# Four attention tiles ahead of the dense layers, eight inside the steps of the first dense block

## The diff under test

Four tiles go through ahead of the dense layer. Tile t of the other eight has its transposes and values in dense step t - 3 and its scores two tiles earlier: the transposes of the first group stand behind the hidden matmuls, those of the second group between the two halves of the outputs, then the values and the scores of tile t + 2. These tiles use banks 6 and 7 alone. Queries and keys of a tile come in one transfer from one queue, and weight units are loaded between the tiles. The low part of unit 0 is split on GpSimd. Unit u is split two steps ahead of its use, not three. The attention slots and probT move to the end of the weight ring and the units wait for them by a function of place (not shown). The warming matmuls become 8 and 3 of 512 columns in place of 32 and 24 of 128.

```diff
+    FIRST = 4
+    BEHIND = FIRST - 1
...
-    AHEAD = 3
+    AHEAD = 2
...
-    WARM_FIRST, WARM_SECOND = 32, 24
+    WARM_FIRST, WARM_SECOND = 8, 3
...
+    UNIT_0_PARTS = {FIRST - 2: (0,), FIRST - 1: (1, 2, 3)}
...
-            side = xT_bank[0] if PARTS[t][0][1] < NBL and x0 else score_bank[t % 2]
+            if t < FIRST:
+                side = bank[6] if PARTS[t][0][1] < NBL and x0 else score_bank[t % 2]
+            else:
+                side = bank[6] if t == FIRST else bank[7]
             return side[:, x0 * OWN:x1 * OWN].rearrange("p (x k) -> p x k", k=OWN)
+
+        pT_at = lambda t, g: pT_bank[t % 2][g] if t < FIRST else bank[7]
+        xT_at = lambda t: xT_bank[t % 2] if t < FIRST else bank[6]
...
-        def load_keys(act, t):
-            n = t % NSLOT
-            if t >= NSLOT:
-                act.wait_ge(s_score, NG * (t - NSLOT + 1))
-            act.dma_start(tile_in[n][:, Q_IN:QK], attn_in[t, :, Q_IN:QK]).then_inc(s_k[n], 16)
...
+            return u == 0 or u >= U0 + LAST_LEAD and u % 2 == 1
...
+                load_queries_keys(t)
             load_values(0)
-            unit = 0
-            for t in range(LEAD, NT + 2):
-                if t < NT:
-                    load_queries(t)
-                if t == CONST_AT:
-                    sp.dma_start(w_gate[:, :, :], w_gate_in).then_inc(s_const_in, 16)
-                    sp.dma_start(const[:, :], const_in).then_inc(s_const_in, 16)
-                if t >= UNITS_FROM:
-                    load_unit(unit)
-                    unit += 1
-                load_values(t - 2)
+            load_queries_keys(LEAD)
+            load_unit(0)
+            for t in range(1, FIRST):
+                load_values(t)
+            load_queries_keys(FIRST)
+            load_unit(1)
+            load_queries_keys(FIRST + 1)
+            unit = 2
+            for t in range(FIRST, NT):
+                load_unit(unit)
+                unit += 1
+                load_values(t)
+                if t + 2 < NT:
+                    load_queries_keys(t + 2)
+            sp.dma_start(w_gate[:, :, :], w_gate_in).then_inc(s_const_in, 16)
+            sp.dma_start(const[:, :], const_in).then_inc(s_const_in, 16)
...
             for t in range(NT):
                 normalise(t)
+                if t in UNIT_0_PARTS:
+                    split_lo(pool, 0, POOL_PARTS, UNIT_0_PARTS[t])
...
-            for t in range(NSLOT):
-                load_keys(act, t)
-            for t in range(-2, NT + 1):
-                if 1 <= t <= NT and t != NT - 3:
+            exps(0)
+            exps(1)
+            for t in range(FIRST):
+                if t:
                     x_high(t - 1)
-                if 0 <= t < NT:
-                    copy_pT(t)
-                if t == NT - 3:
-                    x_high(t - 1)
-                if t + 2 < NT:
+                for g in range(NG):
+                    copy_pT(t, g)
+                if t + 2 < FIRST:
                     exps(t + 2)
-                    if t + 2 + NSLOT < NT:
-                        load_keys(act, t + 2 + NSLOT)
-                elif t == NT - 1:
-                    g_high(0)
-                if t == NT - 4:
+                if t == 1:
                     split_hi(act, 0)
-                if t in split_in_slot:
-                    split_hi(act, split_in_slot[t])
-                if t == NT - 2:
-                    tanh(0)
+            x_high(FIRST - 1)
+            split_hi(act, 1)
+            exps(FIRST)
...
-                if i:
-                    tanh(i)
-                    g_high(i)
+                t = i + BEHIND
+                tanh(i)
+                if FIRST <= t < NT:
+                    copy_pT(t, 0)
+                g_high(i)
+                if FIRST <= t < NT:
+                    copy_pT(t, 1)
+                    if t + 1 < NT:
+                        exps(t + 1)
                 for u in splits_in_step.get(i, []):
                     split_hi(act, u)
+                if FIRST <= t < NT:
+                    x_high(t)
...
+            inverse(1)
             less_max(2, 0)
-            for t in range(NT + 1):
-                if t + 1 < NT - 1:
-                    inverse(t + 1)
-                if t == NT - 1:
-                    gated(0)
-                if t >= 1:
-                    x_low(t - 1)
-                if t + LEAD < NT:
-                    maximum(t + LEAD, 0)
-                    less_max(t + LEAD, 0)
-                if t == NT - 3:
-                    split_lo(dve, 0)
-                    inverse(NT - 1)
-                elif t == NT - 1:
-                    g_low(0)
-                if t in split_in_slot:
-                    split_lo(dve, split_in_slot[t])
+            maximum(3, 0)
+            inverse(2)
+            less_max(3, 0)
+            x_low(0)
+            inverse(3)
+            for t in range(1, FIRST):
+                x_low(t)
+            maximum(FIRST, 0)
+            less_max(FIRST, 0)
+            split_lo(dve, 1)
+            inverse(FIRST)
...
             for i in range(STEPS):
-                if i:
-                    gated(i)
-                    g_low(i)
+                t = i + BEHIND
+                gated(i)
+                g_low(i)
                 for u in splits_in_step.get(i, []):
                     split_lo(dve, u)
+                if FIRST <= t < NT:
+                    if t + 1 < NT:
+                        inverse(t + 1)
+                    x_low(t)
+                if FIRST < t + 2 < NT:
+                    maximum(t + 2, 0)
+                    less_max(t + 2, 0)
...
-                pe.wait_ge(s_q[n], 16 * (t // NSLOT + 1))
-                pe.wait_ge(s_k[n], 16 * (t // NSLOT + 1))
-                if t >= 2:
+                pe.wait_ge(s_qk[n], 16 * (t // NSLOT + 1))
+                if 2 <= t < FIRST:
                     pe.wait_ge(s_sub, parts_done(t - 2))
+                elif FIRST <= t < FIRST + 2:
+                    pe.wait_ge(s_xlo, t - 1)
+                elif t >= FIRST + 2:
+                    pe.wait_ge(s_pTa, NG * (t - 1))
                 for x0, x1 in GROUPS:
                     dst = part_scores(t, x0, x1)
                     for x in range(x0, x1):
...
                                              tile_in[n][side, k0:k0 + OWN], start=True, stop=True)
                     last.then_inc(s_score, 1)
 
-            def transposes(t):
-                if t >= 2:
-                    pe.wait_ge(s_pTa, NG * (t - 1))
-                for g, (x0, x1) in enumerate(GROUPS):
-                    pe.wait_ge(s_norm, NG * t + g + 1)
-                    for x in range(x0, x1):
-                        last = pe.transpose(pT_bank[t % 2][g][0:KEYS, (x - x0) * P:(x - x0 + 1) * P],
-                                            window_weights(t, x), ident[:, :])
-                    last.then_inc(s_pT, 1)
+            def transposes(t, g):
+                x0, x1 = GROUPS[g]
+                pe.wait_ge(s_norm, NG * t + g + 1)
+                if 2 <= t < FIRST:
+                    pe.wait_ge(s_pTa, NG * (t - 2) + g + 1)
+                elif t >= FIRST and g:
+                    pe.wait_ge(s_pTa, NG * t + g)
+                elif FIRST <= t < NT - 1:
+                    pe.wait_ge(s_sub, parts_done(t + 1))
+                elif t == NT - 1:
+                    pe.wait_ge(s_pTa, NG * t)
+                for x in range(x0, x1):
+                    last = pe.transpose(pT_at(t, g)[0:KEYS, (x - x0) * P:(x - x0 + 1) * P],
+                                        window_weights(t, x), ident[:, :])
+                last.then_inc(s_pT, 1)
...
                 pe.wait_ge(s_v[n], 16 * (t // NSLOT + 1))
-                if t >= 2:
+                if 2 <= t < FIRST:
                     pe.wait_ge(s_xlo, t - 1)
+                elif t == FIRST:
+                    pe.wait_ge(s_sub, parts_done(t))
+                elif t > FIRST:
+                    pe.wait_ge(s_xlo, t)
...
-            def outputs(i, banks, own_hi, own_lo, width, f, nf):
+            def outputs(i, banks, own_hi, own_lo, width, f, nf, some=None):
...
-                for j in range(tiles):
+                for j in range(tiles) if some is None else some:
...
                 if i == 0:
-                    pe.wait_ge(s_pTa, NG * NT)
-                elif i == 1:
-                    pe.wait_ge(s_xlo, NT)
+                    pe.wait_ge(s_pTa, NG * FIRST)
...
-                    pe.matmul(bank[7][:, 0:P], ones[:, :], ones[:, :], start=True, stop=True)
+                    pe.matmul(bank[7][:, :], ones[:, :], ones[:, :].rearrange("p (a q) -> p a q", a=1)
+                              .to_broadcast([P, 4, P]), start=True, stop=True)
 
             pe.wait_ge(s_pool_c, 1)
             keep_warm(WARM_FIRST)
...
                 scores(t)
             keep_warm(WARM_SECOND)
             pe.wait_ge(s_pool_c, 4)
-            for t in range(NT):
-                transposes(t)
-                if t == NT - 3:
-                    values(NT - 4)
```

(114 more changed lines are left out.)

## What the kernel has to compute

```python
for c in range(nc):                       # attention, chunk by chunk
    scores = scale * q_c @ k_full.T       # 32 queries x 64 keys (8 memory + 16 + 32 + 8)
    a = exp(scores - max); a = a / (sum(a) + 1e-9)
    out[c] = a @ v_full
h = x @ w_in                              # dense, 1536 x 512 @ 512 x 2048
x = (h * sigmoid(1.702 * h)) @ w_out      # 1536 x 2048 @ 2048 x 512
e = argmax(x @ w_gate)                    # experts, gate_w = softmax at e
out = gate_w * (relu(x @ w1[e]) @ w2[e])  # for tokens within the expert's capacity
```

## The kernel as it stood

| | before |
|---|---|
| median time | 521.79 us |
| range of 3 runs | 521.29 to 523.21 us |
| the profiled execution's own time | 522.06 us |
| span of the profile | 520.3 us |
| TensorE (PE) busy | 494.5 us, 95% |
| VectorE (DVE) / ScalarE (ACT) / GpSimd (POOL) busy | 312.9 / 219.8 / 161.1 us |
| mean granted TensorE clock | 0.981 |

### Profiler output for the unedited kernel

How to read it: one execution, slowest core, us unless ns; L and a number is a source line. 1 busy time by engine, 2 the same in 40 slices (tenths; PEclk the granted TensorE clock), 3 DMA queues, 4 the chain that set the end, 5 groups by cost and what they waited for, 6 DMA issues and landing times.

```text
span 520.3 us, 9477 instructions
## 1 busy us (share of the span) xinstructions
PE 494.5 (95%) x3576; PEld 412.7 (79%) x3576; DVE 312.9 (60%) x678; ACT 219.8 (42%) x384; POOL 161.1 (31%) x186
## 2 busy tenths in 40 slices
PE   5978899999999999999999999999999999999993
PEld 4866788888888888788888878788988788888882
DVE  3566564444336777423677787874567878738750
ACT  2446463343331221222221356522357867837620
POOL 2223200000000000110000007426237999999942
PEclk9789899999999999999999999999999999999997
DMA  8899569920020000020232226313786996966100
GB/s 283 246 242 287 204 226 337 287 82 0 1 81 1 1 2 0 6 76 0 83 117 85 81 82 209 117 43 123 243 294 213 359 355 223 353 245 221 45 27 32
DMA packets 28446, 76.92 MB, mean 148 GB/s; under 512 B 5471, under 2 KB 5471, under 8 KB 28128
## 3 DMA queue, kind: packets, MB, share of 16 engines
q1 hardware_dynamic: 22656, 65.64, 38.5%
q0 software_dynamic: 4000, 6.32, 3.4%
q10 hardware_dynamic: 1728, 4.13, 2.5%
HBM read 62.92 MB, written 19.96 MB: 159 GB/s over the span
## 4 chain that ended last, share of the span: by engine, by line
PE 87%; issue 4%; DVE 3%; ACT 2%; DMA 2%; ACTq 0%; POOL 0%; POOLq 0%; DVEq 0%
PE bank L1298 9%; PE bank L1300 9%; PE bank L1299 9%; PE bank L1342 8%; PE bank L1343 8%; PE bank L1344 8%; PE bank L1311 7%; PE bank L1568 3%; PE bank L1313 3%; PE bank L1274 3%; PE bank L1570 2%; PE bank L1572 2%; PE bank L1571 2%; PE bank L1289 2%; PE bank L1264 2%
## 5 line engine op out<-in xcount | busy, mean ns | idle before, releaser
L540 POOL DMA_INDIRECT dispatched_rows<-rows,slot_idx x12 | 12.9, 1071 | 262.2 <-DVE slot_idx L1037 259.5
L383 POOL TENSOR_TENSOR w_lo<-raw,w_hi 128x256 fp32r<-128x256 f32 x100 | 88.8, 921 | 9.9 <-ACT w_hi L367 9.8
L628 ACT ACTIVATE g<-bank 128x512 f32<-128x512 f32 x48 | 28.7, 599 | 128.6 <-PE bank L1300 128.5
L367 ACT ACTIVATE w_hi<-raw 128x1024 fp32r<-128x1024 f32 x80 | 82.0, 1050 | 0.0
L383 DVE TENSOR_TENSOR w_lo<-raw,w_hi 128x1024 fp32r<-128x1024 f32 (+1 forms) x61 | 71.9, 1188 | 8.1 <-ACT w_hi L367 8.0
L1298 PE MATMUL bank<-x_hi,w_hi 128*128 128x512 f32 x192 | 76.1, 396 | 0.7 <-DVE w_lo L383 0.7
L1342 PE MATMUL bank<-w_hi,g_hi 128*128 128x512 f32 x192 | 76.0, 396 | 0.0
L1343 PE MATMUL bank<-w_lo,g_hi 128*128 128x512 f32 x192 | 75.8, 395 | 0.0
L1344 PE MATMUL bank<-w_hi,g_lo 128*128 128x512 f32 x192 | 75.8, 395 | 0.0
L1300 PE MATMUL bank<-x_hi,w_lo 128*128 128x512 f32 x192 | 75.6, 394 | 0.0
L1299 PE MATMUL bank<-x_lo,w_hi 128*128 128x512 f32 x192 | 75.4, 393 | 0.0
(11 more groups left out here) (154 smaller groups left out, 837.6 us busy)
## 6 DMA issues: line engine op xcount, KB each, us to landing
raw<-expert_units SPq DMA_DIRECT2D x64, 512.0 KB, 6.3
raw<-dense_units SPq DMA_DIRECT2D x16, 512.0 KB, 7.1
dispatched_rows<-empty SPq DMA_DIRECT2D x26, 257.0 KB, 11.7
slot_rows<-dispatched_rows SPq DMA_DIRECT2D x26, 257.0 KB, 3.3
tile_in<-attention_tiles SPq DMA_DIRECT2D x12, 384.0 KB, 6.6
tile_in<-attention_tiles ACTq DMA_DIRECT2D x12, 336.0 KB, 7.3
tile_in<-attention_tiles SPq DMA_DIRECT2D x12, 256.0 KB, 6.7
gate_rows<-gate_rows SPq DMA_DIRECT2D x2, 1024.0 KB, 5.2
```

The source lines that it names most:

```text
L367: act.activation(w_hi[u % RING][:, :], raw[u % RING][:, :], ACT.Copy).then_inc(s_whi, 1)
L383: last = engine.tensor_tensor(w_lo[u % RING][:, part], raw[u % RING][:, part], w_hi[u % RING][:, part].bitcast(F32), ALU.subtract)
```

## On the chip

| | before | changed |
|---|---|---|
| median, 4 runs each | 522.5 us | 516.8 us |
| range | 521.29 to 523.68 | 515.47 to 517.33 |
| the profiled execution's own time | 522.06 us | 517.33 us |
| span of the profile | 520.3 us | 515.6 us |
| mean granted clock | 0.981 | 0.986 |

What follows compares the result with a forecast made beforehand. The prediction took arriving data, not TensorE, to bound the kernel ahead of the dense layers. Loss falls from 18.8 to 10.6 us, a gain of 8.2 us: 521.8 - 8.2 = 513.6 us, range 509.5 to 517.8.

Steps and rivals of the forecast that it cites:

- TensorE is not what bounds the stretch ahead of the dense layers: Ahead of the dense layers, arriving data bounds: DMA full at 303 GB/s from 10 to 15 us, TensorE working 1.66 us.
- TensorE waits there for arriving tiles: Ahead of the dense layers, waits for tiles were named as part of the 18.8 us lost, without their own size.
- The loss before: Kernel before, up to 70 us: 70 - 40.0 - 11.2 = 18.8 us lost to tile waits, warming matmuls and low clock.
- 0.4 us for each dense matmul: Up to 70 us, 28 dense matmuls at about 0.4 us each make 11.2 us of TensorE work.
- a tile costs 3.33 us: Per tile at full clock: scores 1.10, transposes 1.08, values 1.15 us, 3.33 in all; twelve make 40.0 us.
- The first dense matmul, forecast for 25 us: Changed kernel, start of dense work: last values end near 23 us, splitting x puts this matmul at about 25 us.
- no hand-over inside the steps: In steps with a tile, 2.4 to 4.8 us of dense matmuls cover copies of 0.6 us, so no wait.
- the loss left over: Changed kernel, ahead of step 0: 14.4 us of work by about 25 us, so 10.6 us stay lost.
- The way to the other side: Eight steps, scores on one bank: each waits over 1 us, clock falls; 12 us, 525.5 us; chance slower 0.05.

## Review

### Why the gain was forecast rightly and its terms weren't

The main cause of the measured gain of 5.7 us (1.1%; 4.66 us between the two profiled executions at dense step 9): TensorE gets its instructions in blocks of 256, and while the transfers fill all DMA engines a block can come late, so that TensorE stops in the middle of a group of matmuls whose operands are there, with a stretch at the lower clock behind the longer stops. The kernel before, with twelve tiles in a row, meets five such stops, 10.0 us; the changed one, with four tiles ahead of the dense steps, meets three, 5.2 us.

With the tile loads past the fourth taken out and the weight units held, the form before reaches step 9 after 103.23 us in place of 113.88, 10.65 us earlier; the changed form after 106.07 in place of 109.22, 3.15 us earlier. Without the traffic the changed form is the slower one by 2.84 us. So the changed kernel's lead of 4.66 us is there only with the traffic. (10.65 - 3.15 - 2.84 = 4.66 follows from the four times and is no check of them; either quiet form still has one stop, 3.08 and 2.57 us, while the first loads run.)

Three things in the traces tie the stops to late instructions. First, the places: of all instructions of TensorE, weight loads and semaphore instructions included, 449, 1217, 1473, 1985 and 2241 lie ahead of the five stops of the kernel before. The eight traces of this case have 27 such stops, and each comes after 449 plus a multiple of 256 instructions. Second, each block of 256 has one packet of 16,384 bytes on the instruction queue. In the kernel before those of the five late blocks landed at 12.70, 28.41, 34.22, 44.75 and 51.69 us, and TensorE went on at 14.14, 29.64, 35.59, 46.39 and 53.25. Each of the 27 stops ends 1.2 to 1.7 us after such a packet has landed. Third, the start of the packet. Ahead of the last four stops before it began 1.8, 3.4, 3.0 and 4.2 us after TensorE had begun the block ahead; in the same kernel without the traffic the seven packets from 21.6 us on began 0.1 to 1.1 us after that, and none of their blocks has a stop. The packets themselves took 0.9 to 1.4 us either way, so what grows is the time before they begin. Tiles in a row use up a block in 3.4 to 4.2 us at full clock (without the traffic, 25 to 44 us). The dense steps of the changed kernel that hold a tile take about 8 us for one, and so they forgive a packet that begins 4 us after the block ahead.

That TensorE is not what bounds the stretch ahead of the dense layers, and that the gain lies there, was right. That TensorE waits there for arriving tiles was mostly wrong: waits for tiles are 2.5 us before, against 10.0 us of stops that no data explains. The forecast read full DMA engines beside an idle TensorE as a wait for data. The very stretch that it went by, 10 to 15 us with 1.66 us of work, has 3.34 us of idle time, and all of it is the first stop, from 10.80 to 14.14 us; the list of waits, which says "issue", would have told it apart.

The loss before, put at 18.8 us up to 70 us, rested on 0.4 us for each dense matmul. This term was mis-sized: a dense matmul lasts 0.40 us in the rows, but the next one starts 0.23 us after the start of the first. A plain dense step of 24 takes 5.55 us, not 9.5. Two rows of the changed kernel's step 7 show it:

```profile
85.31 0.40 PE L1378 MATMUL bank<-w_lo,g_hi 128*128 128x512 f32 x1
85.54 0.40 PE L1379 MATMUL bank<-w_hi,g_lo 128*128 128x512 f32 x1
```

The 28 dense matmuls by 70 us were 6.5 us of work and not 11.2, so the loss was about 4.7 us larger than forecast by this term alone. The Trainium skill, "Perfetto Trace Analysis", section "Summary: the profiler window per engine type", has TensorE's window end at an estimated end. These rows fit that: each is given 0.40 us, though the next starts 0.23 us after it.

That a tile costs 3.33 us was close: inside a step it costs 3.22 (8.77 - 5.55). It too was a sum of durations that overlap; ahead of the steps one tile starts 3.12 us after the other at full clock (24.21 and 27.33 us).

The first dense matmul, forecast for 25 us, came at 30.07. Here the forecast had no term for the stops, and this is the step that failed most. Two stops of 2.38 and 2.67 us stood ahead of it, 5.05 us in all, and dense step 0 then began at the lower clock, its matmuls 0.63 us long. With the transfers held back until the scores of tile 4 were done, the second stop went, the first dense matmul came at 27.70 us, and the kernel took 515.13 us.

That no hand-over inside the steps (scores to softmax, transposes to copy) makes TensorE wait was right from step 2 on: TensorE is busy 10.00 of 10 us from 50 to 60 us at full clock. In step 1 it waits 1.96 us for the softmax of tile 5. Step 0 has no outputs of its own, 2.8 us of matmuls and no more, and on VectorE the maximum of tile 5 stands behind the activation of step 0 and the split of a weight unit, which ends at 38.89 us.

```profile
37.66 1.23 DVE L391 TENSOR_TENSOR w_lo<-raw,w_hi 128x1024 fp32r<-128x1024 f32 x1 [0.26 <-ACT w_hi L375]
...
39.80 0.69 DVE L892 TENSOR_TENSOR less<-bank,neg_max 128x512 f32<-128x512 f32 x1
...
40.64 0.62 PE L1305 MATMUL bank<-ident,prob 128*96 128x128 f32 x4 [1.96 <-DVE less L892]
```

So the loss left over was 20.6 us and not 10.6 (to step 9), and the loss before 25.3 and not 18.8 (to 70 us): both terms were too small, by 10.0 and by 6.5 us, and most of the error went out in their difference, which was luck. The gain came out at 5.7 us for 8.2 forecast, and 516.8 us for 513.6.

The way to the other side, 12 us of waits and low clock in the eight steps, didn't come true (513.6 + 12 is 525.6 us, not 525.5). A real one stood elsewhere: with eight tiles ahead and four inside, and the rest of the change kept but for a later load and split of the first weight unit, the kernel took 523.3 us, 0.3% slower than before, with 10.7 us of stops.

What stays open: no trace here records when a block of instructions is asked for, so what its packet waits behind before it begins is inferred from the runs without traffic. Nor is a moved tile safe by itself: with eight tiles ahead two of the five stops, 2.56 and 2.07 us, fell inside the dense steps. Their packets began 4.7 and 10.1 us after the block ahead, and why the second took so long isn't known. How the gain divides between the move and the other parts isn't settled either: with all twelve tiles ahead and the rest of the change kept, again but for the first weight unit, the median was 519.28 us, but between 515.6 and 522.5, and the one trace of it is of an execution of 522.22 us.

### What to carry to other kernels

Small matmuls in a row use up instructions fast, and while the DMA engines are full the next block can come late: look for idle TensorE marked "issue" in the middle of a group before calling a stretch bound by data. Count TensorE's instructions between two such stops: a multiple of 256 gives them away. Two cures are seen here: put the small matmuls between large ones, or let the transfers run dry ahead of the place where the next stop is due, which took away a stop of 2.67 us (515.13 us for 516.8, a difference of medians that the intervals don't yet settle). Price a run of matmuls by the distance of their starts, and never by the mean duration of one.

### What the runs showed of the hardware

The stops last 0.2 to 3.6 us and come only after 449 plus a multiple of 256 instructions of TensorE, about every 126 matmuls with their weight loads, in kernels with different warming matmuls and a different order of the loads. With full transfers many of these places, though not all, have a stop. Where the DMA engines had a share of 0.02 to 0.03, from 20 to 40 us of the kernel before without its traffic, none has. In no trace does one of the first eleven blocks begin less than 1.2 us after its packet has landed. This line of the changed kernel's page (queue, packets, MB, share) gives the size of an instruction packet, 0.64 MB / 39 = 16.4 KB:

```profile
q8 instruction: 39, 0.64, 0.5%
```

The Trainium skill, "Advanced Engine Details and Errata", section "ISA Cache", states cache lines of 16 KB, 256 instructions each. The trace agrees: the packets have this size, and the stops of the kernel before lie 768, 256, 512 and 256 instructions apart.

The granted clock fell behind such idle times and not in the filled steps: 0.57 at 30 to 34 us of the changed kernel (1.00 being 2.4 GHz and 0.50 the lower level, 1.2 GHz), after a stretch with 1.33 us of work in 4 us, against 1.00 in every 10 us from 50 to 510 us.
